# Tiles 2 and 3 by seven block products in an attention and two-feed-forward kernel, with all chunks' tokens evacuated raw

**Trace summary.** How to read it: one execution, slowest core, us unless ns; L and a number is a source line. 1 busy time by engine, 2 the same in 40 slices (tenths; PEclk the granted TensorE clock), 3 DMA queues, 4 the chain that set the end, 5 groups by cost and what they waited for, 6 DMA issues and landing times.

```text
span 473.3 us, 7475 instructions
## 1 busy us (share of the span) xinstructions
PE 463.5 (98%) x2734; PEld 379.1 (80%) x2734; DVE 394.7 (83%) x725; ACT 285.5 (60%) x502; POOL 92.3 (20%) x159
## 2 busy tenths in 40 slices
PE   7999999999999999999999999999999999999997
PEld 5677778778888878888888888888888888888887
DVE  6999988999999989887789899999678889775670
ACT  6999999656657565544555665544355645654451
POOL 4989860000000000000000000000193042010100
DMA  8998864000000000000022432331500000011011
GB/s 298 355 337 326 320 240 179 3 0 1 0 1 0 0 2 0 1 0 1 1 89 90 136 107 91 93 114 38 179 0 24 23 22 25 0 46 44 1 45 46
DMA packets 13719, 38.79 MB, mean 82 GB/s; under 512 B 1776, under 2 KB 4464, under 8 KB 12528
## 3 DMA queue, kind: packets, MB, share of 16 engines
q1 hardware_dynamic: 11808, 32.45, 18.9%
q0 software_dynamic: 1296, 5.24, 3.8%
q10 hardware_dynamic: 576, 0.60, 0.4%
HBM read 35.13 MB, written 3.15 MB: 81 GB/s over the span
## 4 chain that ended last, share of the span: by engine, by line
PE 82%; DVE 8%; ACT 7%; issue 1%; DMA 1%; SPq 0%; ACTq 0%; DVEq 0%
PE ps L1526 8%; PE ps L1528 8%; PE ps L1527 8%; PE ps L1456 8%; PE ps L1458 8%; PE ps L1457 8%; ACT probs L570 5%; PE ps L1590 4%; PE ps L1592 4%; PE ps L1591 4%; PE ps L1600 3%; PE ps L1598 3%; PE ps L1599 3%; PE ps L1572 2%; PE ps L1543 2%; PE ps L1403 2%
## 5 line engine op out<-in xcount | busy, mean ns | idle before, releaser
L1456 PE MATMUL ps<-tok_hi,bank_a_hi 128*128 128x512 f32 x192 | 75.3, 392 | 0.5 <-DVE tok_lo L964 0.2
L1526 PE MATMUL ps<-gate_hi,bank_b_hi 128*128 128x512 f32 x192 | 74.9, 390 | 0.7 <-issue 0.4
L1457 PE MATMUL ps<-tok_lo,bank_a_hi 128*128 128x512 f32 x192 | 74.7, 389 | 0.0
L1458 PE MATMUL ps<-tok_hi,bank_a_lo 128*128 128x512 f32 x192 | 74.7, 389 | 0.0
L1528 PE MATMUL ps<-gate_hi,bank_b_lo 128*128 128x512 f32 x192 | 74.7, 389 | 0.0
L1527 PE MATMUL ps<-gate_lo,bank_b_hi 128*128 128x512 f32 x192 | 74.7, 389 | 0.0
L649 ACT ACTIVATE quad<-ps 128x1024 f32<-128x1024 f32 x23 | 23.7, 1029 | 56.6 <-DVE rest L1102 56.6
L570 ACT ACTIVATE probs<-negs,small 128x256 f32<-128x256 f32 (+1 forms) x96 | 45.9, 485 | 0.7 <-DVE small L926 0.4
L475 POOL TENSOR_SCALAR probs<-probs,small 128x256 f32<-128x256 f32 (+1 forms) x96 | 44.1, 484 | 11.1 <-DVE small L937 11.0
L1084 DVE SCALAR_TENSOR_TENSOR quad<-quad,small,absh 128x1024 f32<-128x1024 f32 x23 | 29.5, 1282 | 18.1 <-ACT absh L652 17.9
L652 ACT ACTIVATE absh<-ps,small 128x1024 f32<-128x1024 f32 x23 | 25.7, 1116 | 30.2 <-PE ps L1528 30.1
(11 more groups left out here) (172 smaller groups left out, 1007.5 us busy)
## 6 DMA issues: line engine op xcount, KB each, us to landing
v_sb<-in_v_win SPq DMA_DIRECT2D x8, 704.0 KB, 5.8
bank_a_raw<-in_w_in SPq DMA_DIRECT2D x4, 1024.0 KB, 8.1
bank_b_raw<-in_w_out SPq DMA_DIRECT2D x4, 1024.0 KB, 6.8
out_dram<-out_sb SPq DMA_DIRECT2D x11, 256.0 KB, 2.0
q_sb<-in_q_t SPq DMA_DIRECT2D x14, 192.0 KB, 4.7
k_sb<-in_k_win SPq DMA_DIRECT2D x7, 384.0 KB, 7.1
k_sb<-in_k_win SPq DMA_DIRECT2D x7, 320.0 KB, 5.2
bank_a_raw<-in_w_in SPq DMA_DIRECT2D x8, 256.0 KB, 2.7
```

The source lines that it names most:

```text
L1456: pe.matmul(banks(bank, 1), bank_a_hi[:, f, ws], x_hi, start=(k == 0), stop=False)
L1457: pe.matmul(banks(bank, 1), bank_a_hi[:, f, ws], x_lo, start=False, stop=False)
L1458: mm = pe.matmul(banks(bank, 1), bank_a_lo[:, f, ws], x_hi, start=False, stop=(k == KT - 1))
L1526: pe.matmul(banks(4 + k, 1), bank_b_hi[:, f, ws], g_hi, start=first, stop=False)
```

**Starting point.**

- time, median of 3: 474.9 us (474.79 to 475.21)
- the profiled execution: 475.15 us, span 473.3 us, granted TensorE clock 1.00
- TensorE busy: 463.5 us, 98% of the span, 2734 matmuls
- VectorE, ScalarE, GpSimd busy: 394.7 (83%), 285.5 (60%), 92.3 us (20%)
- chain that ended last: TensorE 82%, VectorE 8%, ScalarE 7%

**Computes.**

```python
def _moe_ref(x, w_in, w_out, a, b):
    h = x @ w_in                                   # 1536x512 @ 512x2048
    h2 = h * h; h3 = h2 * h
    P = a[0] + a[1] * h + a[2] * h2 + a[3] * h3
    Q = 1.0 + np.abs(b[0]) * np.abs(h) + np.abs(b[1]) * h2
    return (P / (Q + 1e-06)) @ w_out               # @ 2048x512

def _moe2_ref(x, w_in, w_out, g_ln):
    h = x @ w_in                                   # 1536x512 @ 512x1024
    e = np.exp(h - np.max(h, axis=-1, keepdims=True))
    solu = h * e / (np.sum(e, axis=-1, keepdims=True) + 1e-09)
    mu = np.mean(solu, axis=-1, keepdims=True)
    var = np.mean((solu - mu) ** 2, axis=-1, keepdims=True)
    return ((solu - mu) / np.sqrt(var + 1e-06) * g_ln) @ w_out
```

**Modification.** The first pair by seven products is pair 1 (tiles 2 and 3) and not pair 2; tiles 0 and 1 alone stay plain. All three chunks' outputs are now copied out of PSUM raw (before, chunk 0 was copied as a high part and VectorE took the low part from PSUM); the parts of tiles 0 and 1 are made later, in chunk 1, by one instruction each. The token sums of pair 1 need no longer wait for the last down matmul. TensorE's order at the transition is changed: the first two products of pair 1 stand between turn 0 and down 0, the two mixed products between turn 1 and down 1, and the last three behind down 1. The lists of ScalarE and VectorE are reordered to match. The diff, cut to its core (index changes `sums[p % 2]` to `sums[(p - FIRST_MIXED) % 2]` left out):

```diff
-FIRST_MIXED = 2
+FIRST_MIXED = 1
+PLAIN = 2 * FIRST_MIXED
...
         def token_sums(p):
             c, n = p // 2, 4 * (p - FIRST_MIXED)
-            pool.wait_ge(mid_raw, KT * c)
+            pool.wait_ge(mid_raw, KT * (c + 1))
             if p >= FIRST_MIXED + 2:
                 pool.wait_ge(seventh_product, p - FIRST_MIXED - 1)
             elif p == FIRST_MIXED + 1:
-                pool.wait_ge(up_ready, KH)
+                pool.wait_ge(up_ready, PLAIN)
             else:
-                pool.wait_ge(down_done, CHUNKS * FT)
+                pool.wait_ge(gate_lo_ready, N_GROUPS)
...
-        token_sums(2)
+        token_sums(FIRST_MIXED)
         for j in ("1", "3", "2", "4"):
             mix(j)
-        token_sums(3)
+        token_sums(FIRST_MIXED + 1)
...
         def mid_out(c):
-            dst, done = (tok_raw, mid_raw) if c else (tok_hi, mid_hi)
             act.wait_ge(down_done, (c + 1) * FT)
             for k in range(KT):
-                act.activation(dst[:, k, c * CH:(c + 1) * CH], banks(4 + k, 1), ACT.Copy).then_inc(done, 1)
+                act.activation(tok_raw[:, k, c * CH:(c + 1) * CH], banks(4 + k, 1), ACT.Copy).then_inc(mid_raw, 1)
+
+        def plain_high():
+            act.wait_ge(mid_raw, KT)
+            act.activation(tok_hi[:, :, 0:PLAIN * P], tok_raw[:, :, 0:PLAIN * P], ACT.Copy).then_inc(plain_hi, 1)
...
             gate_reciprocal(g)
+            if c == 1 and j == 2:
+                plain_high()
...
         whole_tile(0)
         mid_out(CHUNKS - 1)
+        sums_high(1)
         turn_high(0)
         whole_tile(1)
-        sums_high(FIRST_MIXED)
-        turn_high(1)
-        whole_tile(2)
-        scale_out(0)
         mix_high("1")
         mix_high("3")
-        turn_high(2)
-        whole_tile(3)
-        scale_out(1)
+        copy_first(1)
         mix_high("2")
         mix_high("4")
+        scale_out(0)
+        turn_high(1)
+        sums_high(2)
+        copy_fifth(1)
+        token_high(3)
+        scale_out(1)
+        solu_exp(2)
+        solu_exp(3)
         sums_high(3)
-        copy_first(2)
-        turn_high(3)
-        scale_out(2)
...
+        solu_square(2)
         copy_first(2)
-        solu_square(5)
-        solu_root(4)
-        solu_root(5)
-        scale_out(3)
+        solu_square(3)
+        solu_root(2)
+        solu_root(3)
...
-        def mid_low():
-            for k in range(KT):
-                dve.wait_ge(mid_hi, k + 1)
-                dve.tensor_tensor(tok_lo[:, k, 0:CH], banks(4 + k, 1), tok_hi[:, k, 0:CH].bitcast(F32),
-                                  ALU.subtract).then_inc(mid_lo, 1)
+        def plain_low():
+            dve.wait_ge(plain_hi, 1)
+            dve.tensor_tensor(tok_lo[:, :, 0:PLAIN * P], tok_raw[:, :, 0:PLAIN * P],
+                              tok_hi[:, :, 0:PLAIN * P].bitcast(F32), ALU.subtract).then_inc(plain_lo, 1)
...
         solu_max(0)
         whole_tile(0)
+        token_low(1)
         solu_max(1)
         turn_low(0)
+        sums_low(1)
         whole_tile(1)
+        mix_low(1, "1")
+        tile_c11(1)
+        mix_low(3, "2")
+        turn_low(1)
+        mix_low(2, "3")
+        tile_u2(1)
+        mix_low(4, "4")
         token_low(2)
-        solu_max(2)
-        turn_low(1)
-        whole_tile(2)
+        tile_c12(1)
         sums_low(2)
-        solu_max(3)
-        turn_low(2)
-        whole_tile(3)
...
+        tile_u3(1)
+        tile_c22(1)
+        tile_c21(1)
...
         up_half(1, 1)
         turn(0)
-        for t in range(2 * FIRST_MIXED - 2):
-            up_half(t + 2, 0)
-            up_half(t + 2, 1)
-            turn(t + 1)
-            down2(t)
-        products_first(FIRST_MIXED)
-        turn(2 * FIRST_MIXED - 1)
-        down2(2 * FIRST_MIXED - 2)
-        products_both(FIRST_MIXED)
-        products_last(FIRST_MIXED)
-        down2(2 * FIRST_MIXED - 1)
+        products_first(1)
+        down2(0)
+        turn(1)
+        products_both(1)
+        down2(1)
+        products_last(1)
         for p in range(FIRST_MIXED, TOKEN_PAIRS - 1):
             products_first(p + 1)
             products_both(p + 1)
```

More of the change, by code:

```diff
@@ L250, in attention_feed_forwards @@
     product_ready, rest_ready = sem("product_ready"), sem("rest_ready")
-    down_done, mid_hi, mid_lo, mid_raw = sem("down_done"), sem("mid_hi"), sem("mid_lo"), sem("mid_raw")
+    down_done, mid_raw, plain_hi, plain_lo = sem("down_done"), sem("mid_raw"), sem("plain_hi"), sem("plain_lo")
     block_loaded = {q: sem(f"block_loaded{q}") for q in BLOCK_OF}
@@ L518, in token_sums @@
             elif p == FIRST_MIXED + 1:
-                pool.wait_ge(up_ready, KH)
+                pool.wait_ge(up_ready, PLAIN)
             else:
-                pool.wait_ge(down_done, CHUNKS * FT)
-            s1, s2, s3, s4 = (sums_raw[p % 2][:, i].rearrange("p (k t) -> p k t", k=KH) for i in range(4))
+                pool.wait_ge(gate_lo_ready, N_GROUPS)
+            s1, s2, s3, s4 = (sums_raw[(p - FIRST_MIXED) % 2][:, i].rearrange("p (k t) -> p k t", k=KH) for i in range(4))
             pool.tensor_tensor(s1, token(p, 1, 0), token(p, 1, KH), ALU.add).then_inc(sums_ready, 1)
@@ L704, in mid_out @@
         def mid_out(c):
-            dst, done = (tok_raw, mid_raw) if c else (tok_hi, mid_hi)
             act.wait_ge(down_done, (c + 1) * FT)
             for k in range(KT):
-                act.activation(dst[:, k, c * CH:(c + 1) * CH], banks(4 + k, 1), ACT.Copy).then_inc(done, 1)
+                act.activation(tok_raw[:, k, c * CH:(c + 1) * CH], banks(4 + k, 1), ACT.Copy).then_inc(mid_raw, 1)
+        def plain_high():
+            act.wait_ge(mid_raw, KT)
+            act.activation(tok_hi[:, :, 0:PLAIN * P], tok_raw[:, :, 0:PLAIN * P], ACT.Copy).then_inc(plain_hi, 1)
         def token_high(p):
-            act.wait_ge(mid_raw, KT * (p // 2))
+            act.wait_ge(mid_raw, KT * (p // 2 + 1))
             for k, second in ((0, 0), (KH, 1)):
@@ L736, in solu_exp @@
             act.wait_ge(max_ready, t + 1)
-            if t < 2 * FIRST_MIXED:
+            if t < PLAIN:
                 src, scale = banks(2 * (t % 2), 2), 1.0
@@ L786, in sums_high @@
             elif p == FIRST_MIXED + 1:
-                act.wait_ge(up_ready, KH)
-            act.activation(sums_hi[p % 2][:], sums_raw[p % 2][:], ACT.Copy).then_inc(sums_hi_ready, 1)
+                act.wait_ge(up_ready, PLAIN)
+            act.activation(sums_hi[(p - FIRST_MIXED) % 2][:], sums_raw[(p - FIRST_MIXED) % 2][:], ACT.Copy).then_inc(sums_hi_ready, 1)
         def copy_first(p):
@@ L1159, in _ @@
                 gate_poly(g)
-            if c == 1 and j == 1:
-                mid_low()
             gate_quotient(g)
             gate_rest(g)
+            if c == 1 and j == 3:
+                plain_low()
             if c == 0 and j + 1 < GROUPS:
@@ L1188, in solu_tile @@
             dve.wait_ge(rec_ready, t + 1)
[L1189 to L1194, removed]
+            src = banks(2 * par, 2) if t < PLAIN else solu[par][:]
             dve.scalar_tensor_tensor(solu[par][:], src, st[:, 3:4], e_sb[par][:], ALU.mult, ALU.mult,
@@ L1223, in finish_rstd @@
             st = stat[t % 4]
-            sign = 1.0 if t < 2 * FIRST_MIXED else -1.0
+            sign = 1.0 if t < PLAIN else -1.0
             dve.wait_ge(rs0_ready, t + 1)
@@ L1257, in sums_low @@
             dve.wait_ge(sums_hi_ready, p - FIRST_MIXED + 1)
-            dve.tensor_tensor(sums_lo[p % 2][:], sums_raw[p % 2][:], sums_hi[p % 2][:].bitcast(F32),
+            dve.tensor_tensor(sums_lo[(p - FIRST_MIXED) % 2][:], sums_raw[(p - FIRST_MIXED) % 2][:], sums_hi[(p - FIRST_MIXED) % 2][:].bitcast(F32),
                               ALU.subtract).then_inc(sums_lo_ready, 1)
@@ L1275, in tile_u2 @@
             dve.wait_ge(sixth_product, n)
-            if n == 1:
-                dve.wait_ge(up_ready, 2 * FIRST_MIXED)
-            else:
+            if n > 1:
                 dve.wait_ge(max_ready, 2 * p)
@@ L1522, in down @@
                 if f == 0 and c:
-                    pe.wait_ge(mid_lo if c == 1 else mid_raw, k + 1)
+                    pe.wait_ge(mid_raw, (c - 1) * KT + k + 1)
                 ws = slice(k * P, (k + 1) * P)
@@ L1533, in up_half @@
             par, ts = t % 2, slice(t * P, (t + 1) * P)
[L1534 to L1537, removed]
+            pe.wait_ge(poly_ready, 2 * (N_GROUPS - 2 + t) + 4)
+            if t == 0 and half == 0:
+                pe.wait_ge(plain_lo, 1)
             for k in range(KT):
@@ L1567, in turn @@
             if t == 0:
-                pe.wait_ge(mid_raw, KT + 2)
+                pe.wait_ge(mid_raw, KT * (CHUNKS - 1) + 2)
             else:
@@ L1582, in down2 @@
             elif t == 0:
-                pe.wait_ge(mid_raw, 2 * KT)
+                pe.wait_ge(mid_raw, KT * CHUNKS)
             dst = banks(6 + par, 1)
@@ L1608, in of_sum @@
         def of_sum(p, i):
```

(2 more changed lines are left out.)

**Forecast.** It took TensorE as the limit, never waiting from the last down products to the end before the change; 474.9 - 1.4 (six matmuls) + 3.0 + 2.5 + 1.7 (waits) was given as 479.7 us, range 477.0 to 482.0.

**Outcome.** Slower: a run takes 2.1% more time than it did.

The changed kernel takes 485.4 us (median of 6; 484.67 to 486.21) against 475.1 us (median of 6) for the one before: ratio 1.0213, 95% interval 1.0194 to 1.0232. It is 10.3 us slower, and outside the stated range. It does six matmuls fewer (2728 against 2734).

What follows compares the result with a forecast made beforehand.

Steps and rivals of the forecast that it cites:

- the first wait: Before pair 1's mixed products, about 354.3 us: TensorE stands still 3.0 us, until the mixes' low parts are made at 357.3.
- the second group of waits: Around pair 2's second and seventh products: 2.5 us in all, the seventh starting at 380.1 us instead of 377.6.
- the third wait: Before turn(3): it could start at 382.8 us but the turned low part ends at 384.5, so 1.7 us more.
- Step one: Tiles 2 and 3: 48 up matmuls become 42 as seven products, saving 1.4 us if TensorE stays fed.
- Step two: Before pair 1's mixed products: low part of sums, three wide copies, a short copy and VectorE's low part cost 3.0 us.
- Step three: Pair 2's seventh product waits for u2, written 8.6 us after the previous c21; 2.5 us with the second product's half microsecond.
- Step four: At turn(3): the turn's low part ends 4.4 us after u2, at 384.5 us, adding 1.7 us of wait.
- Step five: Matmuls behind the waits: the forecast had no term for a slower clock and counted 0.2275 us per matmul.

**Why the prediction was wrong.**

The forecast was 479.7 us, slower by 4.8 us; the change made the kernel slower by 10.3 us. The direction and the waits were right in kind. The step that failed is the price of a wait: the forecast counted the time that TensorE stands still and put the matmuls behind it at full speed, and they ran at half clock, which cost 4.2 us in the changed kernel. A second, smaller fault is the size of the first wait, 3.0 us in the forecast and 4.2 measured.

**The main cause of the outcome.** The change saves six matmuls, but TensorE, which had waited for nothing, now stands still for 4.2, 0.7 and 2.0 us, because ScalarE, VectorE and GpSimd have to make the mixed weights and the parts of the first mixed pair in the time of fewer matmuls; and the matmuls behind the two long waits run at half clock. The part of the span behind the first feed-forward, called the tail, grew by 10.1 us: 6.8 are these waits, 4.2 are slow matmuls, about 0.5 is idle time at the waits' edges, and 1.4 come off for the matmuls saved.

**The sum itself.** The five terms of the forecast (474.9 - 1.4 + 3.0 + 2.5 + 1.7) add up to 480.7 us, and not to the 479.7 that stands there. From 480.7 the way to the measured time is: 1.2 more for the first wait, 0.2 more for the second group of waits, 1.7 less for the third wait, which did not come, 4.2 for slow matmuls and about 0.5 at the waits' edges. That makes 485.1 of the 485.4 us.

**Step one, the saving of 1.4 us for six matmuls: right.** The loss hides it, and it showed only when no wait was left: with the lists of all four engines reordered the kernel took 473.3 us, 0.39% less than the kernel before (0.25 to 0.53%), and its tail was 1.9 us shorter. The raw evacuation alone gave a ratio of 0.9988 and left the tail as it was, within 0.1 us.

**Step two, the first wait of 3.0 us: right in its chain, 1.2 us short.** The forecast took VectorE's low part of the sums at 1.22 us, its duration at a moment at which GpSimd was idle; here it fell beside GpSimd's mixes and took 2.55 us. With GpSimd's third mix held back it took 1.22 us again. But the whole wait is not that one instruction: the centring beside the mix grew in turn, and the wait only fell to 4.0 us. The trace of the kernel before could have warned: a VectorE instruction on one column lasted 2.31 us there beside a mix of 2.39 us, and 0.16 us elsewhere.

**Step three, the second group of waits, 2.5 us: right in size and distance.** Measured 0.7 + 2.0 us. The forecast had u2 of the next pair (a sum that VectorE makes and the seventh product needs) come 8.6 us behind the last output of the pair before, and it came 8.6 us behind it (384.99 against 376.41).

**Step four, a third wait of 1.7 us for the turned part of the next tile: real, but not additive.** It did not show in the changed kernel, since TensorE was slow just ahead of it. With both long waits filled by matmuls of no use it came out, at 1.3 us, and so it did without them in the two kernels in which the clock stayed full there (pair 1 with unmixed weights, 1.26 us, and the mixes' high parts made early, 1.30 us). So the waits of the forecast sum to 7.2 us and those measured to 6.8.

**Step five, left out of the sum: the clock.** In the changed kernel the granted clock read 0.50 behind the first wait, and twelve matmuls took 5.26 us in place of 2.73; behind the second long wait twelve took 4.44. With 18 matmuls of no use in the first wait, the same twelve went at full clock and the kernel took 482.7 us, 2.4 less by the ratios to the kernel before. With the second long wait filled as well the matmuls behind that one were fast too, but the third wait took most of the 1.7 us back: 482.1 us. The upper end of the range, 482.0, left no room for slow matmuls.

**The reason for the first wait was first misread after the result, too.** Only reordering ScalarE's and VectorE's lists, so that the mixes' high parts fill ScalarE's idle 4.5 us, left a wait of 3.4 us. Holding GpSimd's token sums back as well brought 1.5 us more off the tail. Moving down 1, the down matmuls of tile 1, behind the last products alone brought nothing clear (484.4 us): ScalarE's output copy of tile 1, which needs them, then waited 8.1 us and held the next pair's exponential.

Left open: why the clock fell behind some waits of 1.9 us and not behind others, and some 0.5 us of the best version, whose tail is 1.9 us shorter where six matmuls are 1.4.

**What to carry to other kernels.**

Where the limiting engine is full, work taken off it pays only if the others can deliver in the shorter time: walk each engine's list in order up to the first instruction that the limiting engine waits for, before counting a matmul saved. A wait of TensorE can cost more than its length: keep a term for slow matmuls behind it, here 2.5 us behind a wait of 4.2 us and 1.7 or nothing behind one of 2.0. And take durations of VectorE instructions that read two operands from SBUF from a moment at which GpSimd works as it will in the new order; keep the two apart by an added wait if need be (1.5 us of tail here, for one wait).

**What the hardware showed that I had not expected.**

VectorE and GpSimd hold each other up by whole instructions. Beside GpSimd's mixes, VectorE's centring took up to 3.24 us in place of 1.28, and an instruction on one column 2.20 in place of 0.16, while instructions with an operand in PSUM kept their 1.2 to 1.3 us. GpSimd's sums of 256 columns took 1.70 us in place of 0.73. The "GPSIMD Engine Reference" of the Trainium skill, section 1, states that GpSimd's interfaces to SBUF are shared with VectorE, with contention for VectorE instructions that have two SBUF inputs; the traces agree: VectorE's product with the exponential, which has one of its two inputs in PSUM, kept 1.29 us beside a mix.

The clock fell to its half level after a wait of 4.2 us, and in the stretch behind one of 2.0 us that began 6.6 us after one of 0.7 us had ended. Where a useless filler stood in the wait it did not fall. A wait of about 1.9 us does not always bring it down: of the seven such waits in the traces (1.85 to 1.95 us, the changed kernel's 2.0 among them, which is 1.95 in the timeline), four had a slow stretch behind them and three did not, among them the same wait for u2 in the same surroundings (0.50 from 385.5 to 388.0 us in the changed kernel, 1.00 from 384 to 388 us in the one with unmixed weights). A slow stretch can also hide a wait: 1.7 us of the one covered 1.3 us of the other.
